# The rounded part of a gated tile: ScalarE's cast or VectorE's copy

### Which function is being tuned?

```python
xn = x / rms * rms_g
g = xn @ w_gate
silu = g * (1.0 / (1.0 + np.exp(-g)))
val = xn @ w_val
x = silu * val @ w_out                 # [4608, 1536] @ [1536, 512]
a = x @ w1; b = x @ w2
return (a * b @ w3) @ w_out2
```

### Which lines change?

ScalarE no longer casts `g_h` into `g_hx[:, 0]`; VectorE copies it with the same rounding. The copy and its waits stand right before VectorE's subtraction, behind the items that VectorE did between the product and the subtraction. The wait for the store that last read the buffer (`rest_stored`) moves to VectorE with it.

```diff
@@ ScalarE, in the loop over slots
-                act.wait_ge(h_ready, n + 1)
-                if t == 1 and k >= 2:
-
-                    act.wait_ge(rest_stored[k % 2], 16 * (k // 2))
-                nc.scalar.copy(g_hx[f % 2][:, 0, HALF * t:HALF * (t + 1)], g_h[:]).then_inc(hh_ready, 1)
@@ VectorE, in the loop over slots
                 for it in behind:
                     if n > 1:
                         item(*it)
+                own = slice(HALF * t, HALF * (t + 1))
+                dve.wait_ge(h_ready, n + 1)
+                if t == 1 and n // 2 >= 2:
+
+                    dve.wait_ge(rest_stored[n // 2 % 2], 16 * (n // 4))
+                nc.vector.tensor_copy(g_hx[f % 2][:, 0, own], g_h[:]).then_inc(hh_ready, 1)
                 dve.wait_ge(hh_ready, n + 1)
-                own = slice(HALF * t, HALF * (t + 1))
                 nc.vector.tensor_tensor(g_hx[f % 2][:, 1, own], g_h[:], g_hx[f % 2][:, 0, own].bitcast(F32),
                                         ALU.subtract).then_inc(hl_ready, 1)
```

### Where does the old version spend its time?

One profiled execution on the slowest core, in us unless ns is written; L12 is line 12 of the kernel. 1 busy time (PEld: TensorE's weight loads), 2 busy tenths in 40 slices (PEclk: granted clock), 3 DMA queues, 4 the chain that ended last, 5 costly groups with the idle time before them and its releaser, 6 DMA issues.

```text
span 1316.8 us, 21795 instructions
## 1 busy us (share of the span) xinstructions
PE 1310.1 (99%) x8618; PEld 1090.7 (83%) x8618; DVE 886.3 (67%) x1394; ACT 420.7 (32%) x808; POOL 121.0 (9%) x92
## 2 busy tenths in 40 slices
PE   9999999999999999999999999999999999999998
PEld 7778878888888888887888899888888888888887
DVE  5668667586575765756754668866766686677666
ACT  5344433444434344444332433311200120112000
POOL 0100101001000010010100531100100010020000
PEclk9999999999999999999999999999999999999999
DMA  9773435343534534333326486845354445545301
GB/s 356 242 271 125 158 123 164 121 167 99 184 94 157 170 119 162 125 121 105 115 76 234 144 312 264 309 141 180 127 176 161 128 119 193 181 146 188 101 0 64
DMA packets 117203, 211.41 MB, mean 161 GB/s; under 512 B 33904, under 2 KB 35952, under 8 KB 114032
## 3 DMA queue, kind: packets, MB, share of 16 engines
q1 hardware_dynamic: 90672, 203.21, 45.1%
q10 hardware_dynamic: 26432, 6.82, 2.3%
HBM read 168.04 MB, written 41.96 MB: 159 GB/s over the span
## 4 chain that ended last, share of the span: by engine, by line
PE 97%; DMA 1%; DVE 1%; issue 0%; ACT 0%; POOL 0%; POOLq 0%; ACTq 0%
PE psum L977 9%; PE psum L978 9%; PE psum L979 9%; PE psum L865 8%; PE psum L866 7%; PE psum L867 7%; PE psum L891 7%; PE psum L890 7%; PE psum L889 7%; PE psum L1020 4%; PE psum L1021 4%; PE psum L1022 4%; PE psum L810 3%; PE psum L831 1%; PE psum L836 1%; PE psum L841 1%
## 5 line engine op out<-in xcount | busy, mean ns | idle before, releaser
L865 PE MATMUL psum<-a_hi,m_hi 128*128 128x288 f32 x768 | 233.1, 303 | 0.9 <-DVE g_s L1612 0.7
L866 PE MATMUL psum<-a_lo,m_hi 128*128 128x288 f32 x768 | 226.4, 295 | 0.0
L867 PE MATMUL psum<-a_hi,m_lo 128*128 128x288 f32 x768 | 226.2, 295 | 0.0
L865 PEld LDWEIGHTS psum<-a_hi,m_hi 128*128 128x128 f32 x768 | 144.2, 188 | 46.6 <-issue 39.3
L1612 DVE SCALAR_TENSOR_TENSOR g_s<-g_s,psum 128x288 f32<-128x288 f32 x192 | 86.0, 448 | 114.0 <-ACT g_s L1286 113.8
L1296 ACT CAST g_hx<-g_h 128x288 fp32r<-128x288 f32 x192 | 83.2, 433 | 219.6 <-DVE g_h L1618 214.1
L891 PE MATMUL psum<-g_hx,wo_lo 128*128 128x512 f32 x384 | 152.0, 396 | 0.0
L890 PE MATMUL psum<-g_hx,wo_hi 128*128 128x512 f32 x384 | 151.4, 394 | 0.0
L889 PE MATMUL psum<-g_hx,wo_hi 128*128 128x512 f32 x384 | 150.6, 392 | 0.2 <-DVE g_hx L1633 0.2
L866 PEld LDWEIGHTS psum<-a_lo,m_hi 128*128 128x128 f32 x768 | 144.3, 188 | 4.2
L867 PEld LDWEIGHTS psum<-a_hi,m_lo 128*128 128x128 f32 x768 | 144.1, 188 | 0.0
(11 more groups left out here) (198 smaller groups left out, 2453.1 us busy)
## 6 DMA issues: line engine op xcount, KB each, us to landing
w_in<-in_w_gate SPq DMA_DIRECT2D x24, 1024.0 KB, 7.3
w_in<-in_w_val SPq DMA_DIRECT2D x24, 1024.0 KB, 5.2
wb_hi<-w_scratch SPq DMA_DIRECT2D x56, 256.0 KB, 2.8
wb_lo<-w_scratch SPq DMA_DIRECT2D x56, 256.0 KB, 3.1
w_hi<-w_scratch SPq DMA_DIRECT2D x49, 256.0 KB, 3.1
w_lo<-w_scratch SPq DMA_DIRECT2D x49, 256.0 KB, 4.2
kT<-in_kT SPq DMA_DIRECT2D x8, 1152.0 KB, 7.2
v_sb<-in_v SPq DMA_DIRECT2D x8, 1152.0 KB, 9.9
```

Of the source, the lines that this page charges most:

```text
L865: nc.tensor.matmul(in_ps[which], hi, a2_hi[:, t, par, :], start=par == 0, stop=False)
L866: nc.tensor.matmul(in_ps[which], hi, a2_lo[:, t, par, :], start=False, stop=False)
L867: last = nc.tensor.matmul(in_ps[which], lo, a2_hi[:, t, par, :], start=False, stop=par == 1)
```

### How fast was the old version?

| | |
|---|---|
| Time, median of 3 | 1319.18 us (1318.69 to 1319.55) |
| Span of the profiled execution | 1316.8 us |
| Own time of the profiled execution | not among the times kept; the three above are of other executions |
| TensorE matmul busy | 1310.1 us, 99% |
| VectorE busy | 886.3 us, 67%, 1394 instructions |
| ScalarE busy | 420.7 us, 32%, 808 instructions |
| GpSimd busy | 121.0 us, 9% |
| Granted TensorE clock | 9 tenths or more in all 40 slices |
| Share of TensorE in the chain that ended last | 97% |

### What was predicted before the run?

TensorE was taken to bound the kernel where the change acts, with at most 1 us to gain; no added VectorE time should reach it, so the terms summed to zero: 1319.0 us, range 1317.0 to 1322.0 us.

### Faster or slower?

Run time stayed within half a per cent, up by 0.32%.

The changed kernel takes 1323.06 us (median of 6, 1321.91 to 1324.08) against 1318.79 us for the kernel before on the same chip (1318.45 to 1319.55). The ratio is 1.0032, with an interval of 1.0021 to 1.0044: slower by 4.3 us. It lies outside the forecast of 1317.0 to 1322.0 us.

The account below looks back on a forecast made before the run.

Parts of the forecast that it names:

- TensorE bounds the kernel and never waited for the split tile: Between 90 and 790 us TensorE waited 0.3 us for VectorE, once, never for the split; at most 1 us to gain.
- The copy costs 0.35 to 0.48 us on VectorE: Each of 192 copies put on VectorE takes 0.35 to 0.48 us, 67 to 92 us more busy time.
- In a plain slot the copy falls into VectorE's idle time, and the tile is ready as early as before: Between product and subtraction VectorE idled 0.50 us, 69.3 us overall; tile ready at the same moment or some 0.1 us earlier.
- The copy behind an item delays some 30 slots by as much as the copy takes, and none of it reaches TensorE: Where VectorE did an item before the subtraction: 0.35 to 0.48 us delay each, 10 to 14 us in all; TensorE unaffected.
- The strongest way to slower: TensorE waits for the gate's psum bank in about half of 30 slots, 0.4 us each: 1325 us; over 0.2% slower: 0.12.

### Why was the prediction wrong?

The forecast was 1319.0 us, no change, within 1317.0 to 1322.0 us; the changed kernel took 1323.06 us, 4.3 us more than the kernel before (ratio 1.0032, 1.0021 to 1.0044). The main cause: in slot 21 of a batch's 24 slots (slot 22 in one batch) GpSimd makes two products of 1.43 us each, and VectorE's new copy and its subtraction, all of whose operands lie in SBUF, are held by them: begun under a product, the copy ended 0.17 to 0.19 us and the subtraction 0.31 to 0.32 us behind its end. They then take up to 1.52 and 1.58 us (309 and 459 ns otherwise), where before only the subtraction was held and ScalarE's cast was not. The tile is ready up to 1.8 us later behind its product, and TensorE, which bounds the kernel, waits for it in slot 22. With ScalarE's cast put back in slot 21 alone the kernel took 1320.12 us; with VectorE's copy in slot 21 alone, 8 of 192 copies, it took 1323.35 us; the kernel before took 1318.28 us beside both.

- **TensorE bounds the kernel and never waited for the split tile.** Right for the kernel before, and TensorE is still busy for 99% of the span. But "never waited" was read as "has slack". The kernel before had as little as 0.06 us between the tile's end and its first use in slot 22 of one batch, and 1.24 us in others; that had to be read per slot. The most that the change could win was put at 1 us, and in slots 1 and 2 TensorE did gain 1.5 us on the trace of the kernel before. In slot 0 ScalarE's tanh began 0.99 us behind the slot's first matmul in place of 1.95, and the distance from the end of `g_s`, which VectorE makes from it, to TensorE's next gate product rose from 0.22 to 1.1 us (medians of six batches). That ScalarE is earlier there because it has no cast to do is likely, not shown by itself. With the copies in slots 0 to 7 and 23 alone and GpSimd's products in quarters the kernel took 1317.08 us, against 1318.31 us with quarters and no copy.
- **The copy costs 0.35 to 0.48 us on VectorE.** Mis-sized on both sides: it took 309 ns in a free slot, under the range, and up to 1.52 us beside GpSimd. The sum of its busy time, 63.3 us, fell just under the 67 to 92 us of the forecast; the mean of 330 ns hid the few long ones. The Trainium skill bears on the short figure: "VectorE: DVE Perf Modes", section "Mode 2×_2P — use both read ports for one tensor", says that a copy from SBUF to SBUF may run two float32 elements a cycle. By it and that page's fixed part of some 150 cycles, an estimate is (150 + 144) / 0.96 GHz = 306 ns; the 309 ns of the trace agree.
- **In a plain slot the copy falls into VectorE's idle time, and the tile is ready as early as before.** This is the step that failed. It holds for nearly all plain slots (0.12 us earlier, and the 69.3 us of idle time became 6.6 us). It fails in slot 21, which is plain on VectorE's own list: the idle time there lay under GpSimd's products, and ScalarE's cast ran through it at its usual 0.43 us. The step looked at VectorE and ScalarE and left out the third engine, although the subtraction's mean of 476 ns stood 18 ns over its median of 458 ns in the kernel before: the same hold was at work there on seven instructions, the longest 1.67 us. The Trainium skill states the rule ("SBUF — State Buffer", section "SBUF: two separate sides"): VectorE and GpSimd share a pair of SBUF ports, whichever starts first has it for its whole instruction, and on VectorE's side this concerns copies in the two-port mode and instructions with two SBUF inputs. Four readings agree: the held copy and subtraction end 0.17 to 0.32 us behind a product's end; with GpSimd's products cut to 8 of 288 columns the longest copy took 311 ns and the kernel 1319.95 us; with the products in quarters no copy took more than 0.66 us and the kernel 1319.94 us, though GpSimd was busy for longer in all; and a product with one operand in PSUM took 0.45 us under GpSimd as anywhere.
- **The copy behind an item delays some 30 slots by as much as the copy takes, and none of it reaches TensorE.** There are seven such slots a batch, 51 in all and not about 30, and one of them is the second of a pair. Their own tiles indeed did not reach TensorE late. But VectorE's next product did: TensorE's work for the next batch's attention in slots 13 and 15 writes the PSUM banks of the gate and the value, and so waits until VectorE has read them in the product of its own slot. Behind the copies of slots 12 and 14 that product ended 0.24 to 0.59 us later, counted from the slot's first matmul. TensorE's waits there rose from 0.3 to 0.8 and 0.6 us in the first batch, where VectorE also splits `wo`, and in slot 15 of the next five batches it started that work some 0.12 us later each time. With the cast put back in slots 12, 14 and 21 alone the kernel took 1318.87 us, against 1320.12 us with slot 21 alone; the intervals of their ratios overlap, so the 1.2 us are likely, not shown.
- **The strongest way to slower**, at 1325 us, had the delay of those copies and the wait for the store that frees the buffer make TensorE wait for the gate's psum bank in 15 slots. The delay did reach TensorE through the gate's and the value's banks, but only in the slots just named and for 1.7 us of lag, not 6. VectorE sat idle 4.6 us in all before its copies, so the wait for the store cost next to nothing. The main cost, GpSimd's hold, is not in it.

By how much later each matmul starts in the changed kernel's trace than in that of the kernel before, it loses 4.3 us in slots 22 and 23 and 1.7 us in 13 to 17, gains 1.5 us in 1 and 2, and loses 0.2 us elsewhere. By this some 0.4 us would be left without the 4.3, but 1.8 us were with the cast put back in slot 21 (1320.12 against 1318.28 us). Each trace is of one execution: that of the kernel before had a span of 1316.8 us where the median was 1315.9, that with slot 21 put back 1317.1 where it was 1318.5. So the small terms are not settled. How much of slot 21's part needs the late items ahead of it is open: with the cast put back only in the seven slots where VectorE does an item between product and subtraction the kernel took 1319.94 us, some 1 us less than the two parts taken as independent would give.

### What carries over to other kernels?

Before moving an instruction to VectorE, look at what GpSimd runs beside it, and at the minimum, median and maximum of its neighbours there, not at the mean: in the kernel before the subtraction had a median of 458 ns and a maximum of 1673, and those few long ones gave the hold away. A bottleneck engine that never waits can still have 0.06 us of slack in one slot of 24, so read the distance between ready and used slot by slot. If the two must meet, cut GpSimd's instruction into short ones, keep an operand in PSUM, or leave the work on ScalarE where they meet and move only the rest. With the copy on VectorE in slots 0 to 7 and 23, ScalarE's cast in the others and GpSimd's products in quarters the kernel took 1317.08 us.

### What did the runs show of the hardware?

- VectorE's copy of 128x288 float32 from SBUF to SBUF took 309 ns, ScalarE's cast of the same tile 433 ns and VectorE's subtraction 459 ns.
- Beside a 1.43 us product of GpSimd the copy took up to 1.52 us and the subtraction up to 1.58 us in the changed kernel, and the subtraction 1.67 us in the kernel before.
- GpSimd's side of it is small: its two products took 2.87 to 3.01 us in all in the changed kernel, against 2.86 us ahead of the gated stage, where no copy or subtraction met them. In the kernel before the second took up to 1.65 us, behind a subtraction that ran across the end of the first.
- ScalarE's cast (0.43 us), VectorE's products with an operand in PSUM (0.45 us) and a reduction of VectorE that reads one tile in SBUF (1.34 us) took their usual times under GpSimd's products.
- Cut in four, the two GpSimd products took 4.02 us in place of 2.87 us, and held the copy and the subtraction by up to 0.35 us at a time.
